# Attention and two expert layers on one core: another place in the queue for half of the values loads, and the roundings of x on ScalarE instead of GpSimd

**Profile.** How to read it: one execution, slowest core, us unless ns; L and a number is a source line. 1 busy time by engine, 2 the same in 40 slices (tenths; PEclk the granted TensorE clock), 3 DMA queues, 4 the chain that set the end, 5 groups by cost and what they waited for, 6 DMA issues and landing times.

```text
span 1019.8 us, 20176 instructions
## 1 busy us (share of the span) xinstructions
PE 1001.6 (98%) x6984; PEld 933.9 (92%) x6984; DVE 868.8 (85%) x1694; ACT 623.5 (61%) x1145; POOL 505.0 (50%) x512
## 2 busy tenths in 40 slices
PE   5999999999999999999999999999999999999998
PEld 5877777787779999999999999999999999999998
DVE  6999999999966899788997899777996789957884
ACT  5776777778674666466665566456564556645543
POOL 6877678678956810486007820386005840077200
PEclk9999999999999999999999999999999999999999
DMA  6599999899845889489986989444795358753664
GB/s 182 157 251 256 262 252 272 235 270 269 245 154 172 287 310 380 151 279 325 313 322 198 290 299 372 163 156 156 260 310 168 110 197 289 245 163 109 240 239 162
DMA packets 146083, 241.45 MB, mean 237 GB/s; under 512 B 11072, under 2 KB 79168, under 8 KB 145984
## 3 DMA queue, kind: packets, MB, share of 16 engines
q1 hardware_dynamic: 145984, 240.17, 73.5%
HBM read 164.76 MB, written 50.59 MB: 211 GB/s over the span
## 4 chain that ended last, share of the span: by engine, by line
PE 58%; DVE 6%; ACT 5%; DMA 4%; SPq 4%; issue 3%; DVEq 0%; ACTq 0%
PE banks L817 7%; PE banks L818 7%; PE banks L819 7%; PE banks L854 6%; PE banks L853 6%; PE banks L852 6%; PE banks L860 5%; PE banks L861 5%; PE banks L862 5%; ACT relu L1052 3%; DMA ring<-w_out_mix 2%; PE banks L732 1%; DVE first_kept L1253 1%; SPq L484 1%; ACT ring L1017 1%
## 5 line engine op out<-in xcount | busy, mean ns | idle before, releaser
L1558 POOL TENSOR_TENSOR ring<-raw,ring 128x256 fp32r<-128x256 f32 x336 | 282.9, 878 | 377.9 <-ACT ring L1017 377.9
L817 PE MATMUL banks<-x_high,ring 128*128 128x384 f32 x672 | 226.6, 337 | 0.7 <-DVE first_kept L1253 0.6
L819 PE MATMUL banks<-x_high,ring 128*128 128x384 f32 x672 | 224.8, 334 | 0.0
L818 PE MATMUL banks<-x_low,ring 128*128 128x384 f32 x672 | 224.6, 334 | 0.0
L853 PE MATMUL banks<-ring,g_high 128*128 128x256 f32 x504 | 142.6, 283 | 0.0
L854 PE MATMUL banks<-ring,g_low 128*128 128x256 f32 x504 | 142.6, 283 | 0.0
L852 PE MATMUL banks<-ring,g_high 128*128 128x256 f32 x504 | 142.6, 283 | 0.0
L817 PEld LDWEIGHTS banks<-x_high,ring 128*128 128x128 f32 x672 | 126.1, 188 | 5.9 <-issue 4.1
L950 ACT ACTIVATE exps<-banks,neg_max 128x576 f32<-128x576 f32 x144 | 107.0, 744 | 37.4 <-DVE neg_max L1199 36.5
L818 PEld LDWEIGHTS banks<-x_low,ring 128*128 128x128 f32 x672 | 126.2, 188 | 0.0
L819 PEld LDWEIGHTS banks<-x_high,ring 128*128 128x128 f32 x672 | 126.1, 188 | 0.0
(11 more groups left out here) (115 smaller groups left out, 2133.5 us busy)
## 6 DMA issues: line engine op xcount, KB each, us to landing
ring<-w_out_mix SPq DMA_DIRECT2D x168, 512.0 KB, 5.0
raw<-w_in_mix SPq DMA_DIRECT2D x48, 896.0 KB, 5.9
w_in_mix<-prep_in SPq DMA_DIRECT2D x18, 896.0 KB, 6.3
w_out_mix<-prep_high SPq DMA_DIRECT2D x16, 896.0 KB, 5.1
w_out_mix<-prep_low SPq DMA_DIRECT2D x16, 896.0 KB, 6.8
prep_in<-w_in SPq DMA_DIRECT2D x64, 128.0 KB, 3.4
prep_out<-w_out SPq DMA_DIRECT2D x64, 128.0 KB, 2.5
k_high<-k_two_high SPq DMA_DIRECT2D x56, 144.0 KB, 3.1
```

What stands on the lines that cost most here:

```text
L817: nc.tensor.matmul(dst, w[:, 0, cols], high, start=(t == 0 and m < 4), stop=False, skip_group_check=True)
L818: nc.tensor.matmul(dst, w[:, 0, cols], low, start=False, stop=False, skip_group_check=True)
L819: mm = nc.tensor.matmul(dst, w[:, 1, cols], high, start=False, stop=(t == KH - 1), skip_group_check=True)
L1558: nc.gpsimd.tensor_tensor(ring_slot(slot)[:, 1, :], raw[q % 2][:, m, :], f32(ring_slot(slot)[:, 0, :]), ALU.subtract).then_inc(w_low_ready, 1)
```

**Old kernel.**

- median of 3 runs: 1021.72 us (1021.69 to 1022.65)
- profiled execution: its own time: 1021.72 us
- profiled execution: span of the profile: 1019.8 us
- busy over the span: TensorE, VectorE, ScalarE, GpSimd: 98%, 85%, 61%, 50%
- 120 to 160 us (attention), of 40 us: TensorE, VectorE, ScalarE, GpSimd: 40.00, 37.02, 29.66, 29.26 us
- DMA share there: 0.92
- 280 to 300 us (end of attention), of 20 us: TensorE: 18.92 us
- granted TensorE clock: 1.00 everywhere

**Reference program.**

```python
scores = scale * np.matmul(q, k.transpose(0, 1, 3, 2))
thresh = np.max(scores, axis=-1, keepdims=True) - tau
scores = np.where(scores >= thresh, scores, -1000000000.0)
scores = scores - np.max(scores, axis=-1, keepdims=True)
attn = np.exp(scores)
attn = attn / (np.sum(attn, axis=-1, keepdims=True) + 1e-09)
x = np.matmul(attn, v)                    # then heads side by side: 2304 x 512
...
h = x @ w_in;  g = h * np.tanh(sp)        # layer 1, sp = softplus(h)
x = g @ w_out
...
h = x @ w_in;  g = h * np.clip(h + 3.0, 0.0, 6.0) / 6.0    # layer 2
return g @ w_out
```

**Modification.** Three things are altered together. The load of the values of the second pair is issued after the next heads' load and the store of mixed weights, instead of before them. The last four of the seven blocks of x for the first round are rounded by ScalarE in steps 2, 4, 6 and 8 of the last attention iteration, instead of by GpSimd after that; `round_x` of GpSimd is gone, and its waits for the places of heads 2 and 3 are made by ScalarE. The first half of the first weights is rounded after step 16 of the last iteration instead of step 15.

```diff
@@ sync queue
                 place_head(it, 1)
-                if it > 1:
-                    load_values(it - 1, 1)
                 if it + 1 < ITS:
                     load_two(it + 1, 0)
                 store_prep_in(0, it - 1)
+                if it > 1:
+                    load_values(it - 1, 1)
                 place_head(it, 2)
@@ ScalarE, round_x
                 after(act, slot_used, slots_before(r - 1, True))
+                if r == 0 and m in (A12_B21, S4_B22):
+
+                    for k in (2, 3):
+                        act.wait_ge(placed[k], PLACED * (ITS - 1))
                 plain = {A11_B11: B11, A12_B21: B21, S4_B22: B22}
@@ ScalarE, attention
                     if it == ITS - 2 and s in (8, 10, 12):
                         round_x(0, X_ORDER[(8, 10, 12).index(s)])
-                    if it == ITS - 1 and s == 15:
+                    if it == ITS - 1 and s in (2, 4, 6, 8):
+                        round_x(0, X_ORDER[3 + (2, 4, 6, 8).index(s)])
+                    if it == ITS - 1 and s == 16:
                         for k in range(HEADS_IT):
                             act.wait_ge(placed[k], PLACED * (ITS - 1))
@@ GpSimd
-            def round_x(m):
-
-                if m in X_MIXES:
-                    pool.wait_ge(x_mixed, X_MIXES.index(m) + 1)
-                else:
-
-                    for k in (2, 3):
-                        pool.wait_ge(placed[k], PLACED * (ITS - 1))
-                plain = {A12_B21: B21, S4_B22: B22}
-                src = x_block(0, plain[m]) if m in plain else x_mix[:, m, :, :]
-                ones = one[:, :].to_broadcast([P, KH * WIDE]).rearrange("p (t n) -> p t n", t=KH)
-                nc.gpsimd.tensor_tensor(x_high[:, m, :, :], src, ones, ALU.mult).then_inc(x_high_ready, 1)
-
-
-            for n, m in enumerate(X_ORDER):
-                if n >= 3:
-                    round_x(m)
+            for m in X_ORDER:
                 rest_x(m)
```

**Estimate beforehand.** The prediction took TensorE, busy nearly all of attention, as the bound, with the sync queue beside it. It summed 1021.7 + 6.5 (queue) + 0.8 (roundings) - 1.0 (later weights) = 1028 us, range 1021.5 to 1034.

**Outcome.** Run time went up by 1.1%.

The changed kernel takes 1032.50 us (median of 4 runs, 1030.48 to 1037.07) against 1022.03 us before; the ratio of the mean times is 1.0108, with a 95% interval of 1.0074 to 1.0142. It is slower by about 11 us, and the span of its profile is 1031.5 us against 1019.8. The last pair's copy of the spread reciprocals (L938), one of the last instructions of attention, starts at 303.34 us before and at 316.03 now. All of the loss, 12.7 us, lies ahead of it; the layers behind it differ by 1 us.

A forecast was written before the change was run, and what follows sets the result against it.

The forecast's parts named there:

- The empty gap: Sync queue, attention: the values load had filled a gap of about 3 us before head 1's placement; now it stays empty.
- the prediction's bound of 2.9 us: Sync queue, attention: its own cycle grows by the empty gap, by up to 2.9 us.
- The late values: Attention, iterations 2 to 6: values behind the 896 KB store land at about 124, TensorE needs them at 122.42; stall some 2 us.
- the stalls don't simply add: Attention: TensorE does not hold the queue, so stalls do not simply add; the queue's own longer cycle counts.
- the raw weights at the end of the queue: End of attention: raw weights come last in the queue, already late by 0.81 us, so its longer cycle reaches them.
- The mis-sized term: Sync queue, attention: 1.3 us lost in each of five iterations, 6.5 us in all.
- The roundings: Four roundings moved from GpSimd to ScalarE, 0.83 us each, sit ahead of evictions: 0.8 us lost.
- The 1.0 us won by rounding the first weights a step later: End of attention: the later rounding frees the tail copy, whose lateness held TensorE 1.08 us; 1.0 us won.
- GpSimd's relief: End of attention: taking roundings off GpSimd is worth nothing, since it waited 3.93 us for the first weights.
- the sign: Whole kernel: slower, chance 0.78, against 0.10 faster and 0.12 within 0.2%.

**Why the prediction was right, and where its sizes were off.**

The main cause of the loss is the place of the second pair's values load in the sync queue. With that load alone moved behind the next heads' load and the store, the kernel took 1033.67 us, a ratio of 1.0122 (1.0099 to 1.0145) to the kernel before, and the complete change gave 1.0108 (1.0074 to 1.0142). The roundings and the later weights alone gave 1.0014 (0.9999 to 1.0030).

**The empty gap.** The prediction said that the values had filled a gap of 3 us, in which the queue waits for the placement of head 1, and that the gap would now be empty. It is: the queue issues nothing for 2.1 to 2.6 us there in each of the five iterations. With the values moved behind the heads' load but still ahead of the store, the kernel took 1027.24 us (ratio 1.0066), so the gap without the store makes up roughly half of the loss. The queue's cycle still grew by less than the prediction's bound of 2.9 us, by 1.9: from the first of the twelve placement copies behind the store to the next load of weights it took 7.8 to 8.3 us, where it had taken 9.9 to 10.6.

**The late values.** A stall of about 2 us was predicted in iterations 2 to 6, from values that land behind an 896 KB store. The profile shows four waits, 4.41, 0.35, 2.12 and 2.98 us, 9.9 us in all, each ended by the values; copies that landed 2.1 to 2.7 us after their issue now took 4.0 to 4.9. The Trainium skill, in "DMA: Bandwidth & Descriptors", section "Queues, rings and completion order", says that each DMA engine takes the descriptors of a ring in ring order; by that rule, small copies inherit the time of a large one issued just ahead, and the longer landing times here agree. The store ahead of the values alone, with the gap filled, cost less: 1024.60 us (ratio 1.0027) and no wait for values, and without the small VectorE addition that is spoken of below that order lost nothing (ratio 0.9999). The two together cost 1.22% against 0.66% and 0.27% alone; that is somewhat more than their sum, though the intervals overlap. There was slack to be used up first: about 2.6 us in iteration 2, where the last tail was issued at 81.18, landed some 2.1 us later and was used at 85.92.

**How the stalls add up.** The prediction reasoned that the stalls don't simply add, because the queue isn't held by TensorE, and that the length of the queue's own cycle counts. This was right and is the most useful reading of the two traces. From one values load to the next the queue took 35.74 us before and 37.64 after; TensorE, from one use of them to the next, 35.95 and 37.66. Where TensorE waits for the values it follows the queue. (With the store first and the gap filled it waited for no values, and its cycle of 36.47 us was longer than the queue's 36.29.) That is also why the waits are uneven (4.41, 0.35, 2.12, none, 2.98): an iteration that lost much gives the queue a lead, which the next one lives on. What the prediction named as the place where the longer cycle comes due, the raw weights at the end of the queue, was not it: in the changed kernel ScalarE no longer waited for them, and the loss came due at the values. An opposite test shows the same: with a small addition on VectorE left out of the kernel before, TensorE came 3.0 us earlier to the last pair, waited 4.64 us for the queue's last load, and the time did not fall (ratio 1.0015, 0.9998 to 1.0031).

**The mis-sized term.** 6.5 us were put down for the queue, 1.3 us for each of five iterations. That 1.3 was chosen between nothing and the gap of 2.9 us and not worked out. It measured 12.8 us. Two things were missed. The cycle grew by 1.9 us an iteration, and ahead of that comes the once-only lateness of the first one, 5.0 us between two pairs of iteration 2. And no cost was put on the clock: behind the three long waits the granted clock fell, to 0.57 on average over 4 us in the worst case, and 12 multiplications took 2.33 to 2.82 us in place of 1.52.

The traces let the 12.8 us be added up in another way. Undisturbed, the first pair of iterations 2 to 5 takes 17.71 us, that of iteration 6 18.43. Against that the three iterations with a long wait lost 6.07, 3.80 and 4.67 us, with waits of 4.41, 2.12 and 2.98: the rest, 1.7 us each time and 5.0 in all, is the lower clock. Waits and clock make 14.9 us. Against them stand 2.3 us by which these pairs of the kernel before exceed the undisturbed ones. They too are gone, since with the addition on VectorE left out these pairs took 17.7 and 18.4 us; in the changed kernel that addition took 0.16 to 0.70 us at their ends, where it had taken 1.18 to 2.15. What remains is 12.6 of the 12.8. The clock's part is no price that could simply have been put on top of the queue's pace: a TensorE that is slower for a while waits less for the next values. That is argued and was not tested, but with the load alone moved only two waits lowered the clock, the waits came to 11.2 us in place of 9.9, and the loss was as large.

The Trainium skill, in "TensorE: Matmul & The Clock Gate", part 1, says that this clock follows how busy TensorE has just been; the trace agrees, as far as each fall stands right behind a long wait and none behind the one of 0.35 us. The length of the wait alone doesn't decide it: in two other kernels of this study the clock fell behind waits of 2.03, 2.68 and 4.99 us, and each cost another 1.4 to 1.7 us, while it stayed at full speed behind waits of 1.78, 2.42 and 2.49 us, which cost less than 0.1 us more than themselves.

**The roundings.** 0.8 us were expected and 1.6 measured in the trace: the last iteration's first pair took 19.32 us instead of 17.71. Evictions that TensorE waits for stand behind the roundings, as was said; of these waits the trace shows 1.0 us for the tail copy, and what took the rest is open. The 1.0 us won by rounding the first weights a step later was 0.77 in the stretch that ends attention. In the changed kernel as a whole it can't be credited to that step alone: with only the values load moved, and the weights as before, the same stretch took 20.86 us in place of 21.77, because TensorE came late enough to find the weights loaded. GpSimd's relief was rightly put at nothing: it waited 13.94 us for the first weights where it had waited 3.93.

**The sum.** 1028 us was forecast and 1032.5 measured, within the range of 1021.5 to 1034; the sign and the mechanism held, and the size of the queue's term was too small by half. That the time is inside the range is owed to the width of the range more than to the sum: 1.3 us for each iteration had no working behind it.

**What to carry to other kernels.**

In an in-order queue, ask of each transfer not only when its data are needed but which wait of the queue it fills: here a load ahead of a wait cost nothing, and behind it, it left the gap empty and lengthened every cycle. Compare the queue's cycle with that of the busiest engine; where they are within 1% of each other (35.7 and 36.0 us here), a busy share of 100% on the engine doesn't mean that there is time to spare on the queue, and here a gain on the engine alone was given back at the next transfer. Small copies issued right behind a store of 896 KB took about 2 us longer to land than in the kernel before; that cost time only where the slack ahead of their use was gone already.

**What the hardware showed beside it.**

A tiny VectorE instruction can take as long as GpSimd's current one. The addition of a constant over 128x9 elements takes 0.16 us when free, but in the kernel before it took this long (timelines of VectorE and of GpSimd):

```profile
96.60 2.15 DVE L1187 TENSOR_SCALAR totals<-sums 128x9 f32<-128x9 f32 x1
```

```profile
94.71 4.02 POOL L1518 TENSOR_TENSOR prep_low<-prep_out,prep_high 128x1792 fp32r<-128x1792 f32 x1
```

They end together, at 98.75 and 98.73; in another kernel of this study a case of 3.12 us ended within 0.03 us of a GpSimd instruction too. The reciprocal over the same nine elements took 0.20 to 0.22 us in all 16 cases where it stood in the addition's place, and none of the 144 operations of the same kind over a single element (the thresholds) took more than 0.22 us. In the order with the store first, leaving the addition out took the time from a ratio of 1.0027 to one of 0.9999. The Trainium skill, in "SBUF — State Buffer", section "SBUF: two separate sides", says that VectorE and GpSimd have a pair of ports in common that one of them holds for a whole instruction, and in "VectorE: DVE Perf Modes", section "Mode 2×_2P — use both read ports for one tensor", that a float32 operation with a constant can use both read ports; the ends that coincide agree with it. Why the operations over one element were spared, neither a page nor a run here shows.

The second thing not expected was the clock's part: of six waits of TensorE between 2.0 and 3.0 us, four (2.03, 2.12, 2.68 and 2.98) were followed by 1.5 to 1.7 us more of loss at the lower clock, and two (2.42 and 2.49) by none. What told them apart no run here shows.
